# Attention and feed-forward in one kernel: a transpose moved, the sums of two heads folded, operands laid out anew

## The diff under test

The last output tile of a batch was transposed by VectorE after it had split the next head's q and k and turned the one after; it is now transposed ahead of them. The sums of the two heads of a pair, each in rows 0 to 111 of `sums`, were each split and multiplied with a 112-row block of ones, four matmuls per pair. Now `sums` has 128 rows (the last 16 zero), ScalarE copies one half of the rows across, VectorE adds the two halves into the head's half of `fold`, and the pair's `fold` is split once and multiplied with a 128x128 block matrix of ones, two matmuls per pair. The denominators of a round move behind its third gap, with `copy_den`, and the first of the direct inversions moves to the next round. The buffers are declared in another order, so that TensorE's operands come first and the two 4-byte columns last.

```diff
-        cap_sb = sb("cap_sb", [P, 1])
-        tanh_scale = sb("tanh_scale", [P, 1])
-        ident = sb("ident", [P, P])
-        qk_nat = [...]; v_nat = [...]
+        w_pair = [sb(f"w_pair{i}", [P, 2, HALF * P], F32R) for i in range(RING)]
+        g_hi, g_lo, x_hi, x_lo, k_stack, q_his, q_los, prob_hi, prob_lo, v_pair
+        sum_hi = sb("sum_hi", [P, S], F32R)
+        sum_lo = sb("sum_lo", [P, S], F32R)
+        ones_block = sb("ones_block", [P, P], F32R)
+        ident, qk_nat, v_nat, prob
+        sums = sb("sums", [P, S])
+        fold = sb("fold", [P, S])
...
+        cap_sb = sb("cap_sb", [P, 1])
+        tanh_scale = sb("tanh_scale", [P, 1])
@@ TensorE, denominators(p)
-                for i in range(2):
-                    pe.wait_ge(sum_hi_ready, 2 * (p - PAIRS) + i + 1)
-                    nc.tensor.matmul(den_ps[:, 0:S], ones_half[i][:, :], sum_hi[i][:, :], start=i == 0, stop=False)
-                    pe.wait_ge(sum_lo_ready, 2 * (p - PAIRS) + i + 1)
-                    last = nc.tensor.matmul(den_ps[:, 0:S], ones_half[i][:, :], sum_lo[i][:, :],
-                                            start=False, stop=i == 1)
+                pe.wait_ge(sum_hi_ready, p - PAIRS + 1)
+                nc.tensor.matmul(den_ps[:, 0:S], ones_block[:, :], sum_hi[:, :], start=True, stop=False)
+                pe.wait_ge(sum_lo_ready, p - PAIRS + 1)
+                last = nc.tensor.matmul(den_ps[:, 0:S], ones_block[:, :], sum_lo[:, :], start=False, stop=True)
@@ TensorE, a round
+                    gap(b, plan[s][2])
                     if s and s % 2 == 0:
                         denominators(n // 2 - 1)
-                    gap(b, plan[s][2])
@@ ScalarE
-            def round_sum(n):
-                act.wait_ge(sums_ready, 3 * (n - H + 1))
-                wait(act, den_done, (n - H) // 2)
-                nc.scalar.copy(sum_hi[n % 2][:, :], sums[:, :]).then_inc(sum_hi_ready, 1)
+            def move_half(n):
+                mine, other = (slice(0, D), slice(D, P)) if n % 2 == 0 else (slice(D, P), slice(0, D))
+                act.wait_ge(sums_ready, 3 * (n - H + 1))
+                wait(act, sum_lo_ready, (n - H) // 2)
+                nc.scalar.copy(fold[mine, :], sums[other, :]).then_inc(half_moved, 1)
+            def round_sum(p):
+                act.wait_ge(fold_ready, 2 * (p - PAIRS + 1))
+                wait(act, den_done, p - PAIRS)
+                nc.scalar.copy(sum_hi[:, :], fold[:, :]).then_inc(sum_hi_ready, 1)
@@ ScalarE, the flush
-                        round_sum(n)
+                        move_half(n)
+                        round_sum(n // 2)
@@ ScalarE, a round
                     if s:
-                        round_sum(n - 1)
+                        move_half(n - 1)
                     soft_exp(2 * n)
                     gap(b, plan[s][0])
                     round_prob(2 * n)
+                    if s and s % 2 == 0:
+                        round_sum(n // 2 - 1)
                     gap(b, plan[s][1])
...
+                    gap(b, plan[s][2])
                     if s and s % 2 == 0 and s // 2 - 1 < COMPACT:
                         copy_den(b * PAIRS + s // 2 - 1)
-                    gap(b, plan[s][2])
@@ VectorE
-            def low_sum(n):
-                dve.wait_ge(sum_hi_ready, n - H + 1)
-                nc.vector.tensor_sub(sum_lo[n % 2][:, :], sums[:, :],
-                                     sum_hi[n % 2][:, :].bitcast(F32)).then_inc(sum_lo_ready, 1)
+            def add_half(n):
+                mine = slice(0, D) if n % 2 == 0 else slice(D, P)
+                dve.wait_ge(half_moved, n - H + 1)
+                nc.vector.tensor_add(fold[mine, :], sums[mine, :], fold[mine, :]).then_inc(fold_ready, 1)
+            def low_sum(p):
+                dve.wait_ge(sum_hi_ready, p - PAIRS + 1)
+                nc.vector.tensor_sub(sum_lo[:, :], fold[:, :], sum_hi[:, :].bitcast(F32)).then_inc(sum_lo_ready, 1)
@@ VectorE, the flush
-                    low_sum(b * H + H - 1)
+                    add_half(b * H + H - 1)
+                    low_sum(b * PAIRS + PAIRS - 1)
@@ VectorE, a round
+                    if s == 0 and b > 1:
+                        turn_rows(b - 2, CO - 1)
                     if H < n < TOTAL - 1:
                         split_qk(n + 1)
                     if TURNED <= n + 2 < TOTAL:
                         turn_qk(n + 2)
-                    if s == 0 and b > 1:
-                        turn_rows(b - 2, CO - 1)
                     split_v(n)
                     if s:
-                        low_sum(n - 1)
+                        add_half(n - 1)
                     sum_chunks(2 * n)
                     gap(b, plan[s][0])
                     low_prob(2 * n)
                     if j >= COMPACT and s % 2 == 1:
+                        invert(b, j, 0)
                         invert(b, j, 1)
                         finish(b, j)
                     gap(b, plan[s][1])
+                    if s and s % 2 == 0:
+                        low_sum(n // 2 - 1)
                     sum_chunks(2 * n + 1)
...
-                    if j >= COMPACT and s % 2 == 0:
-                        invert(b, j, 0)
```

More of the change, by code:

```diff
@@ L116, in sem @@
             return ctx.enter_context(nc.semaphore(name))
-        cap_sb = sb("cap_sb", [P, 1])
-        tanh_scale = sb("tanh_scale", [P, 1])
+        w_pair = [sb(f"w_pair{i}", [P, 2, HALF * P], F32R) for i in range(RING)]
+        g_hi = sb("g_hi", [P, KF, S], F32R)
+        g_lo = sb("g_lo", [P, KF, S], F32R)
+        x_hi = sb("x_hi", [P, PAIRS, S], F32R)
+        x_lo = sb("x_lo", [P, PAIRS, S], F32R)
+        k_stack = [sb(f"k_stack{i}", [P, S], F32R) for i in range(2)]
+        q_his = [sb(f"q_his{i}", [P, S], F32R) for i in range(2)]
+        q_los = [sb(f"q_los{i}", [P, S], F32R) for i in range(2)]
+        prob_hi = [sb(f"prob_hi{u}", [T, 2, S], F32R) for u in range(2)]
+        prob_lo = [sb(f"prob_lo{u}", [T, 2, S], F32R) for u in range(2)]
+        v_pair = [sb(f"v_pair{i}", [T, NT, 2, D], F32R) for i in range(2)]
+        sum_hi = sb("sum_hi", [P, S], F32R)
+        sum_lo = sb("sum_lo", [P, S], F32R)
+        ones_block = sb("ones_block", [P, P], F32R)
         ident = sb("ident", [P, P])
@@ L124, in attention_feed_forward @@
         v_nat = [sb(f"v_nat{i}", [T, NT, P]) for i in range(2)]
[L125 to L129, removed]
-        prob = [sb(f"prob{u}", [T, 2, S]) for u in range(2)]
[L132 to L136, removed]
+        prob = [sb(f"prob{u}", [T, 2, S]) for u in range(2)]
+        sums = sb("sums", [P, S])
+        fold = sb("fold", [P, S])
         o_lo = sb("o_lo", [P, S])
         den_sb = sb("den_sb", [P, S])
+        denom = [sb(f"denom{i}", [P, S]) for i in range(2)]
+        x_raw = sb("x_raw", [P, PAIRS, S])
+        w_raw = [sb(f"w_raw{i}", [P, HALF * P]) for i in range(RAW)]
+        e_sb = [sb(f"e_sb{i}", [P, S]) for i in range(2)]
+        y_rows = sb("y_rows", [P, BLOCKS, CO, BLK])
         den_compact = sb("den_compact", [T, 2, NT])
         recip_compact = sb("recip_compact", [T, 2, NT])
[L141 to L152, removed]
+        cap_sb = sb("cap_sb", [P, 1])
+        tanh_scale = sb("tanh_scale", [P, 1])
         t_ps = pb("t_ps", [P, 512])
@@ L164, in attention_feed_forward @@
         ones_ready = sem("ones_ready")
-        ones_half_ready = sem("ones_half_ready")
+        ones_block_ready = sem("ones_block_ready")
+        sums_cleared = sem("sums_cleared")
         ident_zero = sem("ident_zero")
@@ L186, in attention_feed_forward @@
         sums_ready = sem("sums_ready")
+        half_moved = sem("half_moved")
+        fold_ready = sem("fold_ready")
         sum_hi_ready = sem("sum_hi_ready")
@@ L608, in _ @@
             pe.wait_ge(ones_ready, 2)
-            pe.wait_ge(ones_half_ready, 2)
+            pe.wait_ge(ones_block_ready, 2)
             transpose_qk(2)
@@ L812, in sum_chunks @@
                 if u == 0:
-                    wait(dve, sum_lo_ready, n - H)
-                    nc.vector.tensor_add(sums[:, :], prob[0][:, 0, :], prob[0][:, 1, :]).then_inc(sums_ready, 1)
+                    wait(dve, fold_ready, n - H)
+                    nc.vector.tensor_add(sums[0:T, :], prob[0][:, 0, :], prob[0][:, 1, :]).then_inc(sums_ready, 1)
                 else:
@@ L817, in sum_chunks @@
                         dve.wait_ge(sums_ready, 3 * (n - H) + j + 1)
-                        nc.vector.tensor_add(sums[:, :], sums[:, :], prob[1][:, j, :]).then_inc(sums_ready, 1)
-            def low_sum(n):
-                dve.wait_ge(sum_hi_ready, n - H + 1)
-                nc.vector.tensor_sub(sum_lo[n % 2][:, :], sums[:, :],
-                                     sum_hi[n % 2][:, :].bitcast(F32)).then_inc(sum_lo_ready, 1)
+                        nc.vector.tensor_add(sums[0:T, :], sums[0:T, :], prob[1][:, j, :]).then_inc(sums_ready, 1)
+            def add_half(n):
[5 more added lines that the diff above has]
```

(6 more changed lines are left out.)

## What the kernel has to compute

```python
B, H, S, D = 4, 12, 448, 64            # float32; cap = 30; d_model 768, d_ff 2048
scores = (q @ k^T) / sqrt(D)
scores = cap * tanh(scores / cap)
attn   = exp(scores - max);  attn = attn / (sum(attn) + 1e-9)
x      = (attn @ v)                    # heads side by side: 1792 tokens x 768
h      = x @ w_in                      # 768 x 2048
g      = where(h > 0, h, exp(min(h, 0)) - 1)
out    = g @ w_out                     # 2048 x 768
```

## Where the time went without the edit

| What | Before |
|---|---|
| Median of 3 runs | 695.83 us (694.57 to 695.9) |
| Profiled execution, its own time | 694.75 us |
| Span of its profile | 692.9 us |
| TensorE matmul busy | 676.4 us (98%), x3259 |
| VectorE busy | 534.8 us (77%) |
| ScalarE busy | 463.4 us (67%) |
| GpSimd busy | 65.6 us (9%) |
| VectorE sum_lo (112x448) | x36, 615 ns each |
| ScalarE sum_hi (112x448) | x36, 568 ns each |
| VectorE q_los (64x448) | x84, 618 ns each |
| ScalarE o_lo (64x448, a copy between partition halves) | x36, 528 ns each |

### Its profile

The page is one execution under the profiler, slowest core; times in us unless marked ns, Lnnn a source line. Parts: engine busy times, 40 slices in busy tenths (PEclk is TensorE's granted clock), DMA queues, the critical chain, the costliest instruction groups (busy, mean ns, idle before and its releaser), DMA issues.

```text
span 692.9 us, 9384 instructions
## 1 busy us (share of the span) xinstructions
PE 676.4 (98%) x3259; PEld 597.0 (86%) x3259; DVE 534.8 (77%) x857; ACT 463.4 (67%) x635; POOL 65.6 (9%) x99
## 2 busy tenths in 40 slices
PE   8999899998999999999999999999999999999997
PEld 6665799887999889999989989999999999999996
DVE  4898999999989889899798888889998775443000
ACT  6999699989888458879886647878988532321000
POOL 4433100011010000010111000001111000000000
PEclk9999999999999999999999999999999999999999
DMA  6356377798788859798675547889765437886663
GB/s 150 78 152 160 97 270 239 240 307 272 220 250 288 257 166 237 221 230 270 185 222 189 193 148 214 242 220 278 206 194 181 159 115 215 243 266 250 234 210 63
DMA packets 144575, 144.28 MB, mean 208 GB/s; under 512 B 93560, under 2 KB 118544, under 8 KB 138384
## 3 DMA queue, kind: packets, MB, share of 16 engines
q1 hardware_dynamic: 140368, 140.45, 67.0%
q0 software_dynamic: 2304, 2.89, 1.8%
q10 hardware_dynamic: 1856, 0.34, 0.3%
HBM read 112.90 MB, written 30.76 MB: 207 GB/s over the span
## 4 chain that ended last, share of the span: by engine, by line
PE 61%; issue 23%; DMA 9%; DVE 4%; ACT 2%; POOL 1%; SPq 0%; POOLq 0%; DVEq 0%; ACTq 0%
PE acc_ps L499 15%; PE acc_ps L500 14%; PE acc_ps L501 14%; PE o_ps L451 4%; DMA den_rows<-den_sb 4%; DMA recip_rows<-recip_compact 3%; PE s_ps L430 3%; PE s_ps L436 3%; PE o_ps L472 2%; PE o_ps L476 2%; POOL denom L1067 1%; DMA denom<-recip_rows 1%; DVE q_los L778 1%; DMA qk_nat<-in_k 1%; PE den_ps L490 1%
## 5 line engine op out<-in xcount | busy, mean ns | idle before, releaser
L499 PE MATMUL acc_ps<-x_hi,w_pair 128*128 128x448 f32 x379 | 139.5, 368 | 3.9 <-DVE y_rows L920 2.8
L500 PE MATMUL acc_ps<-g_lo,w_pair 128*128 128x448 f32 x384 | 140.8, 367 | 0.0
L501 PE MATMUL acc_ps<-g_hi,w_pair 128*128 128x448 f32 x384 | 140.6, 366 | 0.0
L499 PE MATMUL acc_ps<-g_hi,w_pair 128*128 128x448 f32 x384 | 140.6, 366 | 0.0
L500 PE MATMUL acc_ps<-x_lo,w_pair 128*128 128x448 f32 x379 | 138.9, 366 | 0.0
L501 PE MATMUL acc_ps<-x_hi,w_pair 128*128 128x448 f32 x379 | 138.8, 366 | 0.0
L662 ACT ACTIVATE prob<-s_ps,tanh_scale 112x896 f32<-112x896 f32 x78 | 78.2, 1002 | 44.4 <-PE s_ps L436 44.4
L711 ACT ACTIVATE e_sb<-acc_ps 128x448 f32<-128x448 f32 x64 | 34.6, 540 | 84.8 <-PE acc_ps L501 66.3
L665 ACT ACTIVATE prob<-prob,cap_sb 112x896 f32<-112x896 f32 x84 | 87.9, 1046 | 2.7
L499 PEld LDWEIGHTS acc_ps<-x_hi,w_pair 128*128 128x128 f32 x379 | 71.2, 188 | 11.9 <-issue 4.2
L805 DVE TENSOR_TENSOR prob_lo<-prob,prob_hi 112x896 fp32r<-112x896 f32 x72 | 78.1, 1085 | 2.3 <-ACT prob_hi L673 2.3
(11 more groups left out here) (87 smaller groups left out, 1001.2 us busy)
## 6 DMA issues: line engine op xcount, KB each, us to landing
w_pair<-w_split SPq DMA_DIRECT2D x48, 768.0 KB, 5.2
w_pair<-w_split SPq DMA_DIRECT2D x36, 1024.0 KB, 5.2
w_split<-w_pair SPq DMA_DIRECT2D x16, 768.0 KB, 5.2
w_split<-w_pair SPq DMA_DIRECT2D x12, 1024.0 KB, 7.3
qk_nat<-in_q SPq DMA_DIRECT2D x72, 112.0 KB, 4.7
qk_nat<-in_k SPq DMA_DIRECT2D x70, 112.0 KB, 4.8
w_raw<-in_moe_w_in SPq DMA_DIRECT2D x16, 384.0 KB, 3.9
w_raw<-in_moe_w_out SPq DMA_DIRECT2D x12, 512.0 KB, 5.0
```

Source lines behind the costliest of these rows:

```text
L499: nc.tensor.matmul(acc[:, 0:S], wh, rows_hi(a), start=first and a == 0, stop=False)
L500: nc.tensor.matmul(acc[:, 0:S], wh, rows_lo(a), start=False, stop=False)
L501: last = nc.tensor.matmul(acc[:, 0:S], wl, rows_hi(a), start=False, stop=final and a == blocks[-1])
```

## On the chip

The edit saved 1.1% of the run time.

| What | Before | Changed |
|---|---|---|
| Median | 695.49 us (694.29 to 695.9, 5 runs) | 687.12 us (686.53 to 688.74, 5 runs) |
| Ratio, 95% interval | | 0.9887 [0.9869, 0.9904] |
| Profiled execution, its own time | 694.75 us | 688.34 us |
| Span of its profile | 692.9 us | 686.5 us |
| TensorE matmul busy | 676.4 us, x3259 | 667.3 us, x3223 |

The change takes 8.4 us off the median. TensorE has 36 matmuls fewer, VectorE and ScalarE have over 10 us more to do each.

What follows compares the result with a forecast made beforehand. TensorE was taken to bound the kernel almost everywhere. Savings of 7.3 us (matmuls), 2.5 (transpose) and 1 (addresses), less 1 for new waits, gave 9.8 us off 695.8, so about 686 us, range 678 to 691.5.

Steps and rivals of the forecast that it cites:

- The 36 matmuls: On TensorE, the fold takes four denominator matmuls per pair to two: 36 fewer at 0.20 us each, saving 7.3 us.
- The new waits: In the first stage mixing attention and feed-forward, where VectorE is already busy 152.7 of 162 us, about 1 us comes back.
- Setting the waits for sum_lo against each other: The 2.4 us of waiting go in part; the longer flush chain adds about 1.2 us; taken to cancel.
- The early transpose: Transposing ahead of the q and k split and a turn cuts TensorE's 2.8 us wait for y_rows, saving 2.5 us.
- The addresses: New buffer addresses may change TensorE's matmul step; 1 us allowed as a saving.
- little sign: Matmul step 0.206 us from 107.89 to 109.54 us, 0.20 soon after, at similar addresses: little evidence that address matters.

## Looking back

### Why the prediction was right in its sum and wrong in most of its parts

The prediction was 686 us, the median 687.12 us, so the total holds. Its parts do not hold as they were priced, and that they met in the right sum is luck. A mixed stage below is one in which the attention of one batch runs together with the feed-forward of the batch before; there are three.

**The main cause of the measured outcome** is not the removed matmuls but the early transpose and the new addresses. These two alone, with four denominator matmuls per pair as before, took 689.83 us, a ratio of 0.9910 to the kernel before: 6.3 of the 7.9 us that the full change gives by its ratio of 0.9887. By ratios, in this order, the addresses bring 2.1 us, the transpose 4.2 us more and the fold 1.6 us more.

**The 36 matmuls (forecast: 7.3 us, less 1 us of new waits; hardly paid).** The prediction took the fold's four denominator matmuls per pair down to two at 0.20 us each, all on the engine that sets the end. The count is right (3259 to 3223), and TensorE's busy time fell. But the kernel with everything except the fold took 689.83 us, a ratio of 0.9910 [0.9886, 0.9935] against 0.9887 [0.9869, 0.9904] for the full change. The fold is worth 1.6 us by the ratios, 2.7 us by the medians, and the intervals overlap. Without the early transpose it brought nothing that can be measured: new addresses alone gave a ratio of 0.9970 [0.9958, 0.9981], new addresses and fold 0.9981 [0.9964, 0.9999].

**The new waits (about 1 us forecast, four measured).** This is the step that failed: "there I expect about 1 us back as new waits". In the first mixed stage VectorE is busy for 159 of 169 us before and for 163 of 171 us after. TensorE's waits for `sum_lo` and `sum_hi` there grew from 2.0 us to 5.8 us, its idle time from 4.7 to 8.8 us, and the stage became 2.0 us longer, where 12 matmuls less 1 us of waits had promised 1.4 us shorter. Moving VectorE's subtraction for `sum_lo` earlier cut that wait from 6.1 to 1.6 us in the whole kernel, raised others, and left the time at 688.97 us (685.52 to 693.43). With some 14.5 us of VectorE's work left out of that stage the waits for the two operands fell from 5.8 to 1.1 us, but a wait of 3.69 us for `prob_lo` and a halved clock came, and the stage took 168.65 us. Both runs speak for a full VectorE as the reason of the waits, and against the place of one subtraction. They do not show that a VectorE with room would give the fold's gain back. In the two later stages, with VectorE busy for 142 to 147 of some 160 us, the fold brought 0.5 and 2.2 us.

**Setting the waits for sum_lo against each other (forecast: a wash).** The prediction let the later place of the denominators pay for the longer chain at a batch's end, where the last pair gains a copy and an addition. At a batch's end TensorE did not wait for `sum_lo` at all; the waits, 6.1 us in place of 2.4, came at the pairs before it.

**The early transpose (2.5 us forecast, 3.3 us in the traces).** The mechanism is right. With the fold left out, adding the early transpose to the new buffer order shortened the second and third mixed stages by 1.6 us each (162.86 to 161.23 and 161.99 to 160.36 us), and the 2.8 us of waits for `y_rows` went. By the ratios of these two kernels (0.9970 and 0.9910) it is worth about 4 us, with intervals that hold both 3.3 and 2.5.

**The addresses (1 us forecast, "little sign" seen, 2.1 us measured).** With nothing changed but the order of the declarations, the kernel took 692.74 us, a ratio of 0.9970 [0.9958, 0.9981]. The prediction compared two stretches of one trace, which come from one layout and so could not show what another would do. In the second and third mixed stages single steps from one matmul's start to the next lie near 198, 202 and 206 ns in either layout, but 42 to 47% of them are 206 or 207 ns in all three profiles of the old order, and 24 to 31% in all six of the new. The mean step is 204.4 to 204.6 ns in the old and 203.3 to 203.7 ns in the new. The Trainium skill, "TensorE: Matmul & The Clock Gate", section "Wait — 56ns, not 53.3ns?", puts warm back-to-back matmuls at N / 2.4 GHz plus about 2.5 ns; for 448 columns that is an estimate of 189 ns. This kernel's best long stretch has a mean of 202.7 ns, so the measurement disagrees and decides here.

**What stays open.** The parts do not add up. Putting only the old addresses back into the full change gave 693.46 us, putting only the old place of the transpose back gave 694.08 us, each 6 to 7 us above the full change. Halved clocks are one part of it. With the old addresses back, waits of TensorE of 0.82 and 2.27 us were followed by 3.4 us at a granted clock of 0.50, which is 1.2 GHz, and cost 1.7 us; with the old transpose back there were two such stretches; in the profile of the full change none followed the same waits. The Trainium skill, "TensorE: Matmul & The Clock Gate", section "What's actually happening", describes the same two levels, and the traces agree: the records show 1.00 and 0.50. Only one execution of each kernel has a trace, but every execution has its mean granted clock on record, and one such stretch lowers it by 0.0025. The mean over the executions is 0.9976 for the full change (5), 0.9955 with the old addresses back (12) and 0.9960 with the old transpose back (12), which is about 1.7, 3.1 and 2.8 us of lost time each. So the clock can account for 1.1 to 1.5 us of the 6 to 7 us, and not for the rest. In the one profile with the old addresses back, the last stage ran at 206.7 ns a step in place of 202.7, which is 2.2 us more; how often that happens is not known. That the kernel with the old transpose back also waits again for the denominators' operands in the third mixed stage (1.8 us, none in the full change) is not explained. Which operand's address sets the step was not tried, and neither was the early transpose alone, without the new addresses.

### What to carry to other kernels

Price each stage alone. Here VectorE, which feeds TensorE, was busy for 94% of one stage, and a change that moved work onto it made that stage longer although it took matmuls away. A short wait at a stage's edge, cured by putting one operation first, was worth more here than 36 removed matmuls. The order of declarations was worth 2 us over thousands of equal matmuls, and two stretches of one trace could not show it: compare two layouts. When a forecast of several terms meets the total, take the change apart before you trust the terms.

### What the runs showed of the hardware

- The same kind of matmul, at full clock and without waits, has a mean step that depends on the layout and, at times, on the execution. The last stage, some 560 matmuls without a wait, ran at 202.7 ns a step in eight profiles, two of them with the old buffer order, and at 206.7 ns in one, with the old order; that stage took 119.9 us in place of 117.6.
- Waits of TensorE of 1.1 to 3.7 us led to 3.4 or 6.8 us at half clock in some executions and not in others. The same waits for `sum_hi` and `sum_lo`, 0.8 and 2.3 us, led to it in two of three profiles, and a wait of 2.0 us for `sum_lo` in one of two.
